# Attention scores made as eight 64x32 tiles and turned afterwards; first expert's weights requested and split from the second batch on

## What was changed

- The scores are made turned: for each pair j and half g, one matmul with stT (64 rows, 32 columns) stationary and xT (512 columns) moving writes 32 partitions of bank g. Eight matmuls, each on its own 64x32 part of the array, take the place of sixteen on 128x128. stT is dense now, and heads h and h+4 lie beside each other in xin.
- ACT copies the turned scores to prob2T in two halves; DVE takes the column maxima from there; PE transposes them to rows (eight transposes, as before, the other way), ACT copies the rows to prob in two halves, and DVE takes the row maxima in two halves. The exponentials by columns work in place on prob2T.
- DVE's `find` comes ahead of the row maxima; one more semaphore (batch_ranked) releases it.
- SP requests both halves of the next x after all slot products of batch b-2, no longer one half after the first half of them.
- The first expert's unit 0 is requested at the start, unit 1 with the x of batch 2 and units 2 and 3 one batch earlier than before; POOL makes the low halves after steps 1, 3, 5 and 6, before after steps 3, 4, 5 and 6. Its scatters stand two before and two after `divide`; before, all four stood ahead of it.
- The state transposes and the slots' gate products use 32x64 and 64x32 tiles, and only one layout of the gate weights is loaded.

```diff
-            def scores(s, j):
-                wide = pairs_wide(j)
...
-                for c in range(CH):
-                    at = c * HN + j * 2 * NS
-                    last = nc.tensor.matmul(pA[:, at:at + wide * 2 * NS], xT[:, j, c * P:(c + 1) * P],
...
+            def score(s):
+                for k in range(2):
+                    pe.wait_ge(xT_copied[k], 2 * s + 2)
+                for j in range(PAIRS):
+                    for g in range(2):
+                        own = slice(g * D, (g + 1) * D)
+                        last = nc.tensor.matmul(bank(g)[NS * j:NS * (j + 1), :], stT[own, j, s, :], xT[own, j, :],
+                                                start=True, stop=True)
+                last.then_inc(score_made, 1)
...
+            def turn_scores(s, par):
+                pe.wait_ge(score_copied, 2 * s + 2)
+                for c in range(CH):
+                    for g in range(2):
+                        at = c * HN + g * P
+                        last = nc.tensor.transpose(pA[:, at:at + P], prob2T[par][:, g, c * P:(c + 1) * P], ident[:, :])
+                    if c % 2 == 1:
+                        last.then_inc(scores_turned, 1)
...
             def copy_scores(s, par):
                 act.wait_ge(score_made, s + 1)
-                nc.scalar.copy(prob[par][:, :, :], pA[:, :].rearrange("p (c n) -> p c n", c=CH)
-                               ).then_inc(score_copied, 1)
+                for g in range(2):
+                    nc.scalar.copy(prob2T[par][:, g, :], bank(g)).then_inc(score_copied, 1)
+
+            def copy_rows(s, par):
+                for half in range(2):
+                    act.wait_ge(scores_turned, 2 * s + half + 1)
+                    nc.scalar.copy(prob[par][:, 2 * half:2 * half + 2, :], bank(half).rearrange("p (c n) -> p c n", n=HN)
+                                   ).then_inc(rows_copied, 1)
...
             def softmax(s, par, reuse=None):
                 copy_scores(s, par)
                 copy_pT(s - 1)
+                copy_rows(s, par)
                 exp_columns(s, par)
...
                 copy_slots(b)
-                maxima(s, par)
+                column_maxima(s, par)
+                dve.wait_ge(batch_ranked, r + 1)
+                find(r, par, CH, ROUTE * r + 6, ranks(CH))
+                row_maxima(s, par)
                 copy_turned_slots(b)
-                find(r, par, CH, ROUTE * r + 6, ranks(CH))
...
             def load_x_next(b, par):
-                sp.wait_ge(x_half_used, b - 1)
-                load_x(sp, b, par, 0)
                 sp.wait_ge(sread_made, b - 1)
-                load_x(sp, b, par, 1)
+                for half in range(2):
+                    load_x(sp, b, par, half)
...
             def step(b, par, scattering=True):
                 shift(b, par)
                 if scattering:
-                    scatter(b - 2, par)
+                    scatter(b - 2, par, chunks=range(2))
                 divide(b, par)
+                if scattering:
+                    scatter(b - 2, par, chunks=range(2, CH))
...
             step(0, 0, False)
             step(1, 1, False)
+            split_first(0)
             step(2, 0)
-            for m in range(1, B // 2 - 1):
-                for q in range(2):
-                    step(2 * m + q + 1, 1 - q)
...
+            step(3, 1)
+            split_first(1)
+            step(4, 0)
+            step(5, 1)
+            split_first(2)
+            step(6, 0)
+            split_first(3)
             shift(B - 1, 1)
```

More of the change, by code:

```diff
@@ L69, in build @@
     assert TT == 2 + (BLOCKS - 1) * BIG and BLOCKS % 2 == 1 and K2 == 16 and 5 * (E - 1) >= TT
-    assert B % 2 == 0 and B >= 6 and ST == 2 and TT <= 256
+    assert B == 8 and ST == 2 and TT <= 256
     assert HN == 2 * P and D * 2 == P and CH == 4 and DM == NB and 2 * UNIT == KD * F1 == K1 * DM
@@ L202, in build @@
         score_copied = sem("score_copied")
-        scoreT_made = sem("scoreT_made")
+        scores_turned = sem("scores_turned")
+        rows_copied = sem("rows_copied")
         rowmax_done = sem("rowmax_done")
@@ L237, in build @@
         onehot_done = sem("onehot_done")
+        batch_ranked = sem("batch_ranked")
         ranks_made = sem("ranks_made")
@@ L335, in build, with turned_states @@
         SLOT_LOGITS = bank(1)[:, 0:ST * G8]
+        def turned_states(q, start, end):
+            return area[2 + q][:, :].rearrange("p (j m) -> p j m", j=2)[:, :, start * NS:end * NS].rearrange(
+                "p j (b n) -> p j b n", n=NS)
         HIDDEN = (bank(4), bank(5))
@@ L393, in load_x @@
         def load_x(engine, b, par, half):
-            for h in range(half * HALF, (half + 1) * HALF):
-                engine.dma_start(xin[par][:, :, h, :],
+            for h in (2 * half, 2 * half + HALF, 2 * half + 1, 2 * half + 1 + HALF):
+                engine.dma_start(xin[par][:, :, beside(h), :],
                                  x[bass.ds(b, 1), h].rearrange("o (p c) d -> p (o c) d", c=CH)
@@ L404, in _ @@
             for n, w in enumerate((w_gate, w_ogate)):
[L405 to L411, removed]
+                for g in range(2):
+                    sp.dma_start(gate_by_half[g * D:(g + 1) * D, :, n, :],
+                                 w[g * DM // 2:(g + 1) * DM // 2, :].rearrange("(k d) e -> d k e", d=D)
+                                 ).then_inc(gate_by_half_loaded, 16)
             def load_unit(src, par):
@@ L427, in expert_unit @@
                     load_unit(w2[bass.ds(e, 1), (q - 2) * k * P:(q - 1) * k * P, :].rearrange("o (k p) n -> p (o k) n", p=P), q % 2)
+            for half in (1, 0):
+                load_x(sp, 1, 1, half)
+            expert_unit(0, 0)
+            sp.wait_ge(zero_set, 1)
+            for e in range(E):
+                sp.dma_start(slot_x[e * REGION:e * REGION + P, :], zero[:, :]).then_inc(heads_zeroed, 16)
+            sp.dma_start(slot_x[P:2 * P, :], zero[:, :]).then_inc(heads_zeroed, 16)
             def load_x_next(b, par):
-                sp.wait_ge(x_half_used, b - 1)
-                load_x(sp, b, par, 0)
                 sp.wait_ge(sread_made, b - 1)
-                load_x(sp, b, par, 1)
+                for half in range(2):
+                    load_x(sp, b, par, half)
             for b in range(2, B):
@@ L441, in _ @@
                 if b == 2:
-                    for q in range(2):
[L443 to L451, removed]
+                    expert_unit(0, 1)
+                if b in (B - 4, B - 3):
+                    q = 2 if b == B - 4 else 3
                     sp.wait_ge(weights_split, q - 1)
@@ L576, in step, with split_first @@
                 if scattering:
-                    scatter(b - 2, par)
+                    scatter(b - 2, par, chunks=range(2))
                 divide(b, par)
+                if scattering:
+                    scatter(b - 2, par, chunks=range(2, CH))
+            def split_first(q):
+                pool.wait_ge(hi_split, q + 1)
+                at = W[:, q // 2, :, q % 2 * UNIT:(q % 2 + 1) * UNIT]
+                pool.tensor_tensor(at[:, LO, :], stage[:, q % 2, :], at[:, HI, :].bitcast(F32), ALU.subtract
+                                   ).then_inc(weights_split, 1)
             step(0, 0, False)
             step(1, 1, False)
+            split_first(0)
             step(2, 0)
-            for m in range(1, B // 2 - 1):
-                for q in range(2):
-                    step(2 * m + q + 1, 1 - q)
[L587 to L591, removed]
+            step(3, 1)
[5 more added lines that the diff above has]
+            split_first(3)
             shift(B - 1, 1)
@@ L725, in exp_columns @@
             def exp_columns(s, par):
-                act.wait_ge(colmax_done, s + 1)
+                act.wait_ge(colmax_done, 2 * s + 2)
+                act.wait_ge(scores_turned, 2 * s + 2)
                 for g in range(2):
-                    last = nc.scalar.activation(prob2T[par][:, g, :], pA[:, g * NB:(g + 1) * NB], ACT.Exp,
+                    last = nc.scalar.activation(prob2T[par][:, g, :], prob2T[par][:, g, :], ACT.Exp,
                                                 bias=colmax[par][:, g:g + 1],
@@ L755, in scale_states @@
                 act.wait_ge(stT_made, made)
-                nc.scalar.activation(stT[:, q, 2 * start:2 * end, :],
-                                     area[2 + q][:, 4 * NS * start:4 * NS * end].rearrange("p (j n) -> p j n", n=2 * NS),
+                nc.scalar.activation(stT[:, 2 * q:2 * q + 2, start:end, :], turned_states(q, start, end),
                                      ACT.Copy, scale=SCALE).then_inc(stT_copied, 1)
@@ L763, in _ @@
                 scale_states(q, FIRST, B, 2)
+            copy_rows(0, 0)
             copy_x(2, PAIRS + 1)
@@ L769, in _ @@
             softmax(1, 1)
+            split_first(1, 0)
             step(2, 0)
[L771 to L774, removed]
+            step(3, 1, reuse=1, unit=(1, 1))
+            step(4, 0, reuse=1)
```

(131 more changed lines are left out.)

33 lines of the change are left out of this document (13 added, 20 removed).

## The computation

```python
# x: (8, 8, 512, 64), state: (8, 8, 32, 64)
scores = scale * x @ state.T            # softmax over the 32 slots
xread  = softmax(scores)  @ state
scores2 = scale * state @ x.T           # softmax over the 512 rows
sread  = softmax(scores2) @ x
x = concat([xread, sread], axis=2)      # -> rows of 512
e_idx = argmax(x @ w_gate)              # 8 experts
out[mask] = gate_w * sigmoid(x @ w_ogate)[e] * (relu(x[mask] @ w1[e]) @ w2[e])
h = out @ w_in
g = where(h >= 1, h, where(h <= -1, 0, (h + 1)**2 / 4))
return g @ w_out
```

## The kernel as it stood

| what | value |
|---|---|
| time, median of 3 (range) | 1306.15 us (1304.75 to 1306.26) |
| span of the profiled execution | 1303.3 us |
| busy share over the span, PE / DVE / ACT / POOL | 99% / 73% / 31% / 29% |
| share of PE in the chain that ended last | 94% |
| granted TensorE clock, every slice | 9 of tenths (full) |
| xin loads: count, size, median from issue to landing | 60, 128 KB, 3.3 us |
| first matmul of the first expert (L1789) in the chain | 136.23 us |

### Profiler output for the unedited kernel

The page is one execution under the profiler, slowest core; times in us unless marked ns, Lnnn a source line. Parts: engine busy times, 40 slices in busy tenths (PEclk is TensorE's granted clock), DMA queues, the critical chain, the costliest instruction groups (busy, mean ns, idle before and its releaser), DMA issues.

```text
span 1303.3 us, 20787 instructions
## 1 busy us (share of the span) xinstructions
PE 1287.9 (99%) x6645; PEld 1067.0 (82%) x6646; DVE 951.7 (73%) x2036; ACT 409.0 (31%) x641; POOL 383.7 (29%) x212
## 2 busy tenths in 40 slices
PE   8998999999999999999999999999999999999998
PEld 6887888888888888888888888888888888888887
DVE  4777898999989889857677576675775766757444
ACT  3565333222223322422322222222222222222232
POOL 2487483596663659250000100100001001000010
PEclk9999999999999999999999999999999999999999
DMA  7976363766572747330010000100100001000000
GB/s 177 275 219 175 116 191 107 175 171 167 142 197 72 202 135 215 129 113 17 25 41 17 34 17 17 40 16 14 36 19 37 16 16 40 16 8 33 1 33 17
DMA packets 105675, 113.61 MB, mean 87 GB/s; under 512 B 50321, under 2 KB 69777, under 8 KB 105105
## 3 DMA queue, kind: packets, MB, share of 16 engines
q1 hardware_dynamic: 64016, 64.60, 18.6%
q10 hardware_dynamic: 35136, 30.42, 8.7%
q0 software_dynamic: 6464, 17.86, 3.7%
HBM read 69.83 MB, written 43.02 MB: 87 GB/s over the span
## 4 chain that ended last, share of the span: by engine, by line
PE 94%; DVE 2%; ACT 1%; SPq 1%; DMA 1%; issue 0%; ACTq 0%; POOL 0%; DVEq 0%
PE area L1885 28%; PE area L1899 28%; PE area L1834 16%; PE area L1789 16%; PE area L1565 2%; PE area L1585 1%; SPq L395 1%; PE area L1595 1%; DVE colmax L1092 1%; PE area L1552 0%; ACT prob L718 0%; DVE rowmax L1090 0%; PE area L1607 0%; ACT p L714 0%; DMA st_diag<-in_state 0%
## 5 line engine op out<-in xcount | busy, mean ns | idle before, releaser
L1885 PE MATMUL area<-ys,W 128*128 128x512 f32 (+1 forms) x1728 | 394.2, 377 | 0.0
L1899 PE MATMUL area<-W,gs 128*128 128x512 f32 x1632 | 393.5, 389 | 0.0
L1885 PEld LDWEIGHTS area<-ys,W 128*128 128x128 f32 x1728 | 313.3, 188 | 61.1
L1899 PEld LDWEIGHTS area<-W,gs 128*128 128x128 f32 x1632 | 305.3, 188 | 62.9 <-DVE gs L1447 0.2
L1348 DVE STREAM_TRANSPOSE area<-hrow 32x256 f32<-32x256 f32 x576 | 262.7, 456 | 38.9 <-ACT hrow L804 30.3
L879 ACT ACTIVATE gate<-gate,half_col 128x512 f32<-128x512 f32 (+1 forms) x144 | 100.8, 700 | 376.3 <-DVE gate L1437 374.6
L1437 DVE TENSOR_SCALAR gate<-area 128x512 f32<-128x512 f32 (+1 forms) x144 | 95.3, 662 | 159.1 <-PE area L1885 159.0
L1834 PE MATMUL area<-W,hs 128*128 x888 | 210.5, 393 | 0.0
L681 POOL DMA_INDIRECT out<-orow,out_row x32 | 30.8, 964 | 592.5 <-ACT orow L895 504.2
L1789 PE MATMUL area<-W,xs 128*128 x864 | 201.9, 389 | 0.0
L1834 PEld LDWEIGHTS area<-W,hs 128*128 128x128 f32 x888 | 164.9, 188 | 40.7 <-issue 7.7
(11 more groups left out here) (221 smaller groups left out, 763.0 us busy)
## 6 DMA issues: line engine op xcount, KB each, us to landing
stage<-in_moe_w SPq DMA_DIRECT2D x64, 256.0 KB
stage<-in_moe_w SPq DMA_DIRECT2D x16, 1024.0 KB
sorted_y<-ytile ACTq DMA_DIRECT2D x38, 256.0 KB
tile_y<-ytile ACTq DMA_DIRECT2D x38, 256.0 KB
xtile<-slot_x ACTq DMA_DIRECT2D x144, 64.0 KB
yrow<-sorted_y SPq DMA_DIRECT2D x32, 256.0 KB, 2.6
xin<-in_x SPq DMA_DIRECT2D x60, 128.0 KB, 3.3
stage<-in_moe_w_in SPq DMA_DIRECT2D x4, 1024.0 KB
```

Of the source, the lines that this page charges most:

```text
L1885: last = nc.tensor.matmul(HIDDEN[n % 2][:, 0:width], wq[:, wp, :], ys[par][:, yp, k, 0:width], start=(k == 0 and wp == HI and yp == HI), s ...
L1899: last = nc.tensor.matmul(SUMS[a], gs[n % 2][:, gp, a * P:(a + 1) * P], W[:, q // 2 + 2, wp, at:at + DM], start=(n == 0 and gp == HI and w ...
```

## Expected

The prediction took the attention chain, nearly all on TensorE, as the bound. About 20 us saved, less 5 to 6 us for splits and perhaps 3 us for x, left about 11.5 us: 1294.5 us, 8 times in 10 within 1289 to 1301.

## On the chip

Run time stayed within half a per cent, up by 0.34%.

The changed kernel took 1309.53 us (median of 9 runs, 1308.61 to 1311.79) beside 1305.45 us for the kernel before in the same series. The ratio is 1.0034, with a 95% interval of 1.0024 to 1.0043: slower by about 4 us. The forecast was 1294.5 us. A ratio here is always a kernel's time over that of the kernel before, measured in the same series.

The account below looks back on a forecast made before the run.

Parts of the forecast that it names:

- everything behind the attention stage moves up with it: After the attention stage: all later work starts earlier by whatever each batch saves, about 20 us over eight batches before losses.
- Scores of 1.1 us on eight tiles: Attention scores on TensorE: 3.73 us falls to 1.1 us if the two 64-row halves also overlap, 2.6 us less.
- A period of 11.4 us from batch to batch: Attention stage: one batch follows the next after about 11.4 us in place of 14.2 us.
- the forecast of 4.3 us: From the scores' end to the last row reads: the new order takes about 4.3 us against 4.5, costing nothing.
- GpSimd's subtraction for the low halves of the weights costs 5 to 6 us: Batches with a weight split need over 12 us on GpSimd, delaying the next shift after steps 3, 5 and 6.
- The requests of x cost 3 us: Loads of x, now requested after all slot products with less time to the next transposes, cost perhaps 3 us in all.
- eight batches save about 20 us: Attention stage: the shorter period over eight batches saves about 20 us before the losses.
- The way to the other side: Late x and the rows' longer route add 0.7 us per period, about 1311 us; slower by over 0.2%: chance 0.07.

## Review

### Why the prediction was wrong

**The main cause of the measured outcome.** The change is slower by 4 us because the attention stage gained nothing and a new stall of 4.8 us stands 394 us behind it, where TensorE has left the loop over expert tiles and made eight transposes: 3.0 us without an instruction, then 24 matmuls in 7.20 us in place of 5.46, with the granted clock at 0.51 (the 1.2 GHz level) after that idle time. That the stall comes from the place of the code was shown both ways. The kernel before, with 50 instructions more at its start and nothing else, has the stall and takes 1310.34 us, 1.0031 times the kernel before. The kernel after, moved on by 206 instructions to 256 behind the kernel before, has none and takes 1307.08 us (ratio 1.0005, where the change itself had 1.0034), though the added instructions cost it 2.6 us at the start. With 14 more, the stall comes 14 instructions earlier in the program, among the transposes.

The prediction said that everything behind the attention stage moves up with it by what each batch saves. It doesn't: the new score, state and gate matmuls change the number of TensorE's instructions by 50, and that step was missing. Why the place matters is not shown. The Trainium skill, "Runtime: NRT & Kernel Launch", section "Instruction fetch mechanics", says that instructions are fetched in blocks of 256 one after another, and that a taken branch to a place outside the window forces a fetch. It would fit that the exit of the loop, which jumps over the groups of tiles that aren't needed, starts a fetch, and that TensorE reaches the end of a block before the next one is there. The runs agree as far as they go: a shift of 256 restored the old behaviour, but only one shift of that size was tried, and no trace shows what TensorE waited for.

**Scores of 1.1 us on eight tiles: right.** They take 1.09 us, 2.7 us less than before.

**A period of 11.4 us from batch to batch: wrong, the largest miss within the stage.** The prediction took 2.8 us off the old 14.2. An undisturbed step takes 12.8 to 13.2 us. From the end of the scores to the start of the last row reads the forecast of 4.3 us held, nearly: 82.3 to about 86.9 us. The part that the prediction took over unchanged is what grew. From the transposes of the next x to its scores the kernel before took 4.96 us (90.98 to 95.94), the kernel after 6.46 (88.02 to 94.48). Of these 1.5 us, 1.05 lie between the slot products and the scores: before, the first two pairs' scores ran while the copies of the others were made; now all scores ask for all four copies, and VectorE makes the last one between two steps of the routing (TensorE idle 0.88 to 0.97 us for it). About 0.4 lie ahead of the transposes of the column probabilities, which wait for ScalarE. This is read from the traces; no run undid it alone.

**GpSimd's subtraction for the low halves of the weights costs 5 to 6 us: the size was near by luck, the mechanism wrong.** The prediction had GpSimd too busy, so that its next subtraction of the row maxima comes late. Its own numbers don't give that size: a batch with a low half was to need just over 12 us against 11.4, which in three batches is about 2.5 us. The traces show GpSimd idle for 1.53 us ahead of that next subtraction, waiting for VectorE. What the long one does is hold up VectorE's `found`, a small instruction that computes the rows' places: 2.73 us in place of 0.31, in batches 6 and 7, since `found` was moved ahead of the row maxima and now falls beside the subtraction. The step from batch 6 to 7 took 15.45 us. With the two subtractions replaced by memsets, `found` was short again, the step was 12.96 us and the kernel took 1305.48 us (ratio 0.9993), 5 us less. The Trainium skill, "SBUF — State Buffer", section "Who interferes with whom", says that a VectorE instruction with two SBUF inputs contends with a GpSimd instruction that reads SBUF, and that the one that comes second is blocked whole. `found` reads two SBUF operands, and the trace agrees: it ended with the subtraction, at 100.6 us. The single-input reduction just before it was not held up (0.19 us).

**The requests of x cost 3 us: the wait came and the size was near, but the cause was named only in part.** The prediction had x late because it is requested only after all slot products. Ahead of batch 4 TensorE waited 3.18 us, and the step took 17.5 us in place of 13.1, since the matmuls behind the wait ran at the lower clock. The kernel before lost 0.9 us at the same place (15.1 against 14.2), so the change added about 3.5. With only a store of zeros moved from ahead of that x to behind the last x, and every x requested as late as before, the wait vanished: late requests alone did not make x late, the store ahead of it had to be there. The gain was mostly lost again, as `found` fell beside a subtraction in the next batch, and the ratio was 1.0020.

**The sum.** The prediction let eight batches save about 20 us; only the five steps from batch 2 to batch 7 run in this pattern, and at 2.8 us each they were to give 14 before the losses. Three undisturbed ones gave 3.7 us (14.33, 14.20 and 14.20 before; 12.84, 13.00 and 13.23 after), the late x took 2.35 (17.46 against 15.11) and `found` 1.25 (15.45 against 14.20): nothing left. The last stretch, to the first expert matmul, lost another 1.4 us: `found` takes 2.69 us there too, GpSimd's last subtraction of the row maxima comes late, and the granted clock is 0.76 from 115 to 120 us and 0.56 from 120 to 125 us, with TensorE idle for 1.69 us until `found` and for 1.29 us until ScalarE.

**The way to the other side** had each period grow by 0.7 us, by late x and a longer rows' route. Its time of 1311 us was near by luck: x was late in one batch, the undisturbed steps shrank, and the stall was not in it.

### What to carry to other kernels

When a change adds or removes instructions on an engine that later leaves a long loop or jumps over code, look for idle "issue" right behind the jump before explaining the time by the changed stage; as many spare instructions at the start of the old kernel as the change adds tell the two apart. When a small VectorE instruction is moved, look at what GpSimd is doing at its new place, and not only at what VectorE is. A faster stage is worth what the next waits allow: list, for each wait on TensorE, how long ago it was satisfied in the old trace, because that slack limits the gain.

### What the runs showed of the hardware that was not expected

- Behind a jump, TensorE stood still for 2.9 to 3.2 us in five kernels, and matmuls then ran for some 3 us at half the granted clock (0.51 from 534 to 537 us in the changed kernel). The whole cost was 4.7 to 4.9 us. In the changed kernel moved by 14 instructions it stood still for 3.7 and 0.8 us, 6.5 us in all. In the kernel before and in the changed kernel moved by 206 instructions it did not stand still there.
- A VectorE instruction of four elements a partition took 1.1 to 2.7 us when it began beside a GpSimd subtraction of 4.6 us, ending with it, and 0.17 us otherwise in these kernels. The 0.31 us of the kernel before (89.54 to 89.85 us) ended with a GpSimd subtraction too, one on prob that ended at 89.82.
- Eight 64x32 tiles with 512 fp32 columns each took 1.09 us together (sixteen records), where sixteen 128x128 matmuls for the same scores took 3.8.
